# Copying the inner rows into an fp32r buffer by DMA before they are transposed

**Trace summary.** The page is one execution under the profiler, slowest core; times in us unless marked ns, Lnnn a source line. Parts: engine busy times, 40 slices in busy tenths (PEclk is TensorE's granted clock), DMA queues, the critical chain, the costliest instruction groups (busy, mean ns, idle before and its releaser), DMA issues.

```text
span 381.0 us, 9495 instructions
## 1 busy us (share of the span) xinstructions
PE 368.6 (97%) x3376; PEld 334.5 (88%) x3376; DVE 285.0 (75%) x630; ACT 155.5 (41%) x282; POOL 138.9 (36%) x114
## 2 busy tenths in 40 slices
PE   8999999999999999999999999999999999999992
PEld 6889999999999999999999556799999999999981
DVE  7799889887999897889878568798636863647440
ACT  6547303313221331331441254468525852555520
POOL 2989792831670470100004006413332233223231
PEclk9999999999999999999999999999999999999997
DMA  7996903400701520500037484798975197101011
GB/s 208 342 323 190 316 25 103 124 22 22 222 2 44 137 83 21 187 3 21 22 130 265 150 287 145 260 376 312 314 283 157 62 304 282 34 22 47 23 47 43
DMA packets 32927, 56.75 MB, mean 149 GB/s; under 512 B 3293, under 2 KB 20483, under 8 KB 32752
## 3 DMA queue, kind: packets, MB, share of 16 engines
q1 hardware_dynamic: 30576, 49.84, 40.2%
q0 software_dynamic: 2304, 6.30, 5.4%
HBM read 51.41 MB, written 5.51 MB: 149 GB/s over the span
## 4 chain that ended last, share of the span: by engine, by line
PE 85%; DVE 7%; DMA 3%; issue 2%; ACT 0%; SPq 0%; POOL 0%; DVEq 0%; POOLq 0%
PE bank L1054 16%; PE bank L940 7%; PE bank L942 6%; PE bank L941 6%; PE bank L1360 5%; PE bank L1388 5%; PE bank L1396 5%; PE bank L1392 5%; PE bank L1364 5%; PE bank L1367 5%; PE bank L1377 3%; PE bank L1289 3%; PE bank L1266 3%; DMA arena<-in_k_t 3%; PE bank L957 2%; DVE stage L1700 2%
## 5 line engine op out<-in xcount | busy, mean ns | idle before, releaser
L1054 PE MATMUL bank<-xnT_hi,parts 128*128 128x256 f32 x432 | 64.8, 286 | 0.3 <-ACT xnT_hi L728 0.2
L1700 DVE SCALAR_TENSOR_TENSOR stage<-stage 128x384 f32<-128x384 f32 x81 | 61.0, 799 | 1.3 <-DMA stage<-in_gate_rows 1.1
L1054 PEld LDWEIGHTS bank<-xnT_hi,parts 128*128 128x128 f32 x432 | 56.8, 191 | 1.6 <-ACT xnT_hi L728 0.5
L735 ACT ACTIVATE parts<-bank 128x512 fp32r<-128x512 f32 x36 | 21.4, 594 | 86.5 <-PE bank L1054 86.5
L669 POOL DMA_INDIRECT out_y<-late x14 | 20.5, 1461 | 93.1 <-DVE late L1988 93.1
L940 PE MATMUL bank<-parts 128*128 128x384 f32 x144 | 49.4, 343 | 0.3 <-DVE parts L1589 0.2
L942 PE MATMUL bank<-parts 128*128 128x384 f32 x144 | 48.2, 335 | 0.0
L941 PE MATMUL bank<-parts 128*128 128x384 f32 x144 | 48.2, 334 | 0.0
L817 ACT ACTIVATE parts<-stage (+1 forms) x32 | 46.2, 1487 | 0.9 <-DMA stage<-in_w 0.9
L1957 DVE TENSOR_TENSOR parts<-stage,parts x24 | 41.1, 1753 | 5.0 <-ACT parts L817 4.2
L1054 PE MATMUL bank<-xnT_lo,parts 128*128 128x256 f32 x216 | 37.4, 283 | 0.0
(11 more groups left out here) (258 smaller groups left out, 721.5 us busy)
## 6 DMA issues: line engine op xcount, KB each, us to landing
stage<-in_w SPq DMA_DIRECT2D x36, 768.0 KB, 7.5
stage<-in_w_ch SPq DMA_DIRECT2D x6, 768.0 KB, 9.2
arena<-in_k_t SPq DMA_DIRECT2D x12, 224.0 KB, 5.0
arena<-in_r_t SPq DMA_DIRECT2D x12, 224.0 KB, 4.2
arena<-in_v_rows SPq DMA_DIRECT2D x12, 192.0 KB, 5.1
arena<-in_k_rows SPq DMA_DIRECT2D x12, 192.0 KB, 3.7
x_rows<-stage SPq DMA_DIRECT2D x12, 192.0 KB, 1.9
arena<-in_r_rows SPq DMA_DIRECT2D x10, 192.0 KB, 3.5
```

The costliest lines, as they stand in the source:

```text
L735: act.activation(hT_hi[:, 2 * q:2 * q + 2, :].rearrange("p a t -> p (a t)"), bk[6 + q % 2][:], ACT.Relu).then_inc(h_hi_ready, 1)
L1054: mm = pe.matmul(acc, w[:, k, at], x[:, k, :], start=start and k == 0, stop=stop and k == KD - 1, skip_group_check=first and q == 0)
L1700: dve.scalar_tensor_tensor(spent[n % NSPENT], x2[t % 2], 1.0, wgr[e], ALU.mult, ALU.mult, accum_out=lg[:, t, e:e + 1]).then_inc(s_spent, 1)
```

**Old kernel.**

| what | value |
|---|---|
| median of 3 runs | 382.08 us |
| the profiled execution's own time | 382.9 us |
| its span in the profile | 381.0 us |
| TensorE matmuls (PE) busy | 368.6 us, 97% |
| VectorE (DVE) busy | 285.0 us, 75% |
| ScalarE (ACT) busy | 155.5 us, 41% |
| GpSimd (POOL) busy | 138.9 us, 36% |
| DMA moved | 56.75 MB, mean 149 GB/s |
| TensorE's share of the chain that ended last | 85% |

**Computes.**

```python
def _moe2_ref(x, w_gate, w_local, w1, w2):      # x (2, 768, 384), w1 (8, 384, 1024), w2 (8, 1024, 384)
    logits = np.einsum('bsd,de->bse', x, w_gate)
    local_gate = 1.0 / (1.0 + np.exp(-np.einsum('bsd,de->bse', x, w_local).squeeze(-1)))
    for b in range(B):
        prev_e = -1
        for s in range(S):
            fresh_e = int(np.argmax(logits[b, s]))
            e = fresh_e if s == 0 or local_gate[b, s] < 0.5 else prev_e    # prev_e is never negative here
            prev_e = e
            ...                                                          # p = softmax(logits[b, s])
            h = np.maximum(x[b, s] @ w1[e], 0.0)
            out[b, s] = p[e] * (h @ w2[e])
```

**Change tried.** From slot 1 on, ScalarE issues after each relu a DMA that copies this half of `he` into `he_r`, a buffer of the same size and of type fp32r. TensorE transposes `he_r` with the fp32r identity and waits for the copy; slot 0 is still transposed from `he` in fp32. ScalarE takes the relu of the first half of slot s+1 before the high parts of slot s, and that of the second half where both were before. `he_r` lies in the room of three tensors that are used only while the tokens are sorted.

```diff
-LATE = 9472 + 256 + 1024 - 5 * 384
+LATE = 9472 + 256 + 1024 - 5 * 384 - 3 * S
...
+        with nc.sbuf_tensor("seq", [P, 3 * S], F32) as seq:
+            pass
+        he_r = sb("he_r", [P, F2], F32R)
...
-        hot, rank, freshT = (late([S], BE) for _ in range(3))
+        hot, rank, freshT = (seq[0:BE, i * S:(i + 1) * S] for i in range(3))
...
+        he_moved = [sem(f"he_moved{half}") for half in range(2)]
...
-            def hidden_rows(s):
-                for half in range(2):
-                    act.wait_ge(he_mm, 2 * s + half + 1)
-                    if half == 0:
-                        act.wait_ge(*((heT_mm, 2 * s) if s else (heeT_mm, 2 * NEARLY)))
-                    act.activation(he[:, half * 512:(half + 1) * 512], bk[2 + half][:], ACT.Relu).then_inc(he_ready, 1)
+            def hidden_rows(s, half):
+                at = slice(half * 512, (half + 1) * 512)
+                act.wait_ge(he_mm, 2 * s + half + 1)
+                if s == 0 and half == 0:
+                    act.wait_ge(heeT_mm, 2 * NEARLY)
+                elif s == 1:
+                    act.wait_ge(heT_mm, half + 1)
+                elif s >= 2:
+                    act.wait_ge(he_moved[half], 16 * (s - 1))
+                act.activation(he[:, at], bk[2 + half][:], ACT.Relu).then_inc(he_ready, 1)
+                if s >= 1:
+                    act.wait_ge(he_ready, 2 * s + half + 1)
+                    act.wait_ge(heT_mm, 2 * s - 1 + half)
+                    act.dma_start(he_r[:, at].bitcast(F32), he[:, at]).then_inc(he_moved[half], 16)
...
             def slot(s, live):
                 if s + 2 < NSLOT:
-                    when(act, live, lambda: turned_rows(s + 2))
+                    when(act, live, lambda: (turned_rows(s + 2), hidden_rows(s + 1, 0)))
+                else:
+                    when(act, live, lambda: hidden_rows(s + 1, 0))
...
-                when(act, live, lambda: hidden_rows(s + 1))
+                when(act, live, lambda: hidden_rows(s + 1, 1))
...
                     pe.wait_ge(he_ready, 2 * s + half + 1)
                     if s >= 1:
                         pe.wait_ge(heT_ready, 2 * s + half - 1)
+                    if s >= 1:
+                        pe.wait_ge(he_moved[half], 16 * s)
                     for f in range(4):
-                        at = (4 * half + f) * P
-                        mm = pe.transpose(bk[4 + half][:, f * P:(f + 1) * P], he[:, at:at + P], ident)
+                        at, to = (4 * half + f) * P, bk[4 + half][:, f * P:(f + 1) * P]
+                        if s >= 1:
+                            mm = pe.transpose(to.bitcast(F32R), he_r[:, at:at + P], ident_r[:])
+                        else:
+                            mm = pe.transpose(to, he[:, at:at + P], ident)
                     mm.then_inc(heT_mm, 1)
```

More of the change, by code:

```diff
@@ L920, in _ @@
             turned_rows(1)
-            hidden_rows(0)
+            hidden_rows(0, 0)
+            hidden_rows(0, 1)
             act.wait_ge(rt_v, RT_TABLES)
```

**Forecast.** TensorE's own stream was taken to bound the main slots; 104 transposes x 31 ns = 3.2 us off 382.1 gave 378.9, with a few tenths lost in loaded slots: 379.1 us predicted, range 378.0 to 382.2.

**After the run.** New time over old: 1.0224, so slower.

The kernel with the change takes 390.52 us (median of 6 runs, 388.28 to 394.26), the one before 381.81 us (median of 6 runs). The ratio is 1.0224, with a 95% interval of 1.0197 to 1.0251: about 8.5 us slower, where 379.1 us was forecast. The ratio leaves out the run of 394.26 us, which lies over 1.5% above the fastest and counts as slow. The profiled execution took 390.95 us.

The account below looks back on a forecast made before the run.

Parts of the forecast that it names:

- TensorE sets the time, and eight fp32r transposes are cheaper: Main slots: only TensorE's stream moves the end; 104 inner-row transposes become 31 ns shorter each, 3.2 us saved.
- A copy takes 2 to 3 us, the second half has some 4 us, it fits with a few tenths lost: Between second-half relu and transposes, weight-rounding slots: copy of 2 to 3 us fits some 4 us, few tenths lost.
- The forecast slack of some 4 us: Tightest slots, where weights are rounded: from second-half relu (about 299.37 us) to transposes (303.40 us), some 4 us for its copy.
- The relu and the issue push the high parts of the transposed rows back by about 1 us, which just fits: On ScalarE: earlier first relu (0.5 us) plus copy issue delay heT_hi about 1 us, ended 295.65, used 296.88; just fits.
- The rival that was named: Issue holds ScalarE over 1 us or copy lands after 4 us; 0.5 us in 13 slots, 385.4 us; slower: 0.13.

Follow-up runs that it names:

- the other run without copies: Against the kernel before: relu writes the rounded fp32r buffer itself, fp32r transposes from slot 1, no copies, but the change's early first relu; 379.26 us, 0.9923.

**Why the prediction was wrong.**

The main cause of the 8.5 us is that the copy of the second half of the inner rows lands after its transposes are due, in five of 13 slots. With a copy of the same size issued at the same places and waited for by nobody, the kernel took 1.0027 of the time before instead of 1.0224: 7.5 us. Added to a version that copies only the first half, the second half's copy cost 6.9 us (0.9947 to 1.0128).

- **"TensorE sets the time, and eight fp32r transposes are cheaper": right, but mis-sized.** The prediction took 99 ns for an fp32 transpose against 68 ns for an fp32r one, 31 ns x 104 = 3.2 us; the 68 came from three transposes of gathered rows. Eight in a row took 0.64 us against 0.79, about 19 ns less each. With the fp32r transposes fed by the relu itself and no copy, the kernel took 379.7 us (0.9955), and a slot 9.33 us instead of 9.47: 1.8 us over 13 slots.
- **"A copy takes 2 to 3 us, the second half has some 4 us, it fits with a few tenths lost": this step failed.** The estimate lay between a 192 KB store (1.9 us) and a 768 KB load (7.5 us), both medians over stages with very different traffic. Of the 26 copies of 256 KB in the changed kernel, 13 took 2.3 to 2.9 us and 13 took 4.3 to 7.9 us: their median, 3.6 us, is the time of none. The five that were waited for (us):

| issued at | due after | landed after | TensorE idle |
|---|---|---|---|
| 253.57 | 3.4 | 6.1 | 2.8 |
| 264.21 | 5.0 | 5.9 | 1.1 |
| 273.66 | 6.2 | 6.7 | 0.7 |
| 283.82 | 6.2 | 6.4 | 0.4 |
| 313.32 | 6.3 | 7.9 | 1.8 |

"Due" is the time from the issue to where TensorE began to wait. The forecast slack of some 4 us was not the weak part: in four of the five there was more. These are the landings of the copies in the changed kernel where weights stream (313 to 321.4 us) and where they don't (345 to 372 us), each from its own window:

```profile
he_r<-late ACTq DMA_DIRECT2D x2, 256.0 KB, 7.1
```

```profile
he_r<-late ACTq DMA_DIRECT2D x6, 256.0 KB, 2.4
```

- The trace of before had a warning. In its window from 253.5 to 259.8 us GpSimd's gather and scatter, transfers of another kind but of similar size (each moves 128 rows), took nearly 7 us; in the changed kernel they took 4.2 and 3.6 us between 345 and 372 us, where no weights move.

```profile
stage<-in_w SPq DMA_DIRECT2D x3, 768.0 KB, 8.6
out_y<-late POOLq DMA_INDIRECT x1, 6.7
xg<-x_rows,late POOLq DMA_INDIRECT x1, 6.9
```

- **Contention, shown.** With a third or a quarter of the weight bytes of experts 2 to 7 the changed kernel took 1.0085 instead of 1.0224, and the median landing fell from 3.6 to 2.6 us. Not all came back: two waits of 2.5 us in sum were left, the longer for a copy that took 7.5 us beside transfers of GpSimd's queue. The Trainium skill's page "DMA: Bandwidth & Descriptors", section "Anatomy of one DMA", gives for a DMA issued by GpSimd a fixed 2.0 us plus the bytes at 436 GB/s, an estimate of 2.6 us for 256 KB. With the copies issued by GpSimd they landed in 2.3 us at the least, which is near it, and in 4.6 us in the median and 8.2 at most, which isn't.
- **"The relu and the issue push the high parts of the transposed rows back by about 1 us, which just fits": mis-sized.** ScalarE waits for its own relu, issues for 0.47 us and starts the high parts 1.16 us after the relu's end. The high parts started 1.3 us later than before (1.96 against 0.63 us after the start of the transposes), and TensorE waited in front of the product that uses them, up to 0.8 us in a slot. By the runs the hold, with what the copies' traffic costs by itself, came to 2.7 to 4.0 us: copies nobody waits for took 1.0027, no copies 0.9923 to 0.9955. That the issue's place matters is shown with the first half's copy alone: moved behind the high parts, it took the kernel from 0.9998 to 0.9947 and left slots of 9.37 us, where half of the gain gives 9.40.
- **The clock added to one wait.** After 1.8 us of idling at 319.6 us the granted clock was 0.67 over the next 5.2 us, a mix of 2.4 and 1.2 GHz (columns: us, then busy time of PE, PEld, DVE, ACT, POOL, clock, DMA share, GB/s).

```profile
319.60:321.40 1.80, 0.04 (x1) 0.07 (x1) 1.80 (x2) 0.64 (x2) 1.50 (x2) 1.00 1.06 409
321.40:326.60 5.20, 5.20 (x20) 4.63 (x21) 1.61 (x3) 1.49 (x3) 0.63 (x1) 0.67 1.05 389
```

From the second half's transposes to the next slot's gathered rows took 8.26 us here (321.36 to 329.62) and 6.67 us in a slot at full clock (280.52 to 287.19): 1.6 us more. The wait of 2.8 us at 257 us was not followed by a drop. The 7.5 us have this in them.

- **The rival that was named was right in kind.** It said that the issue holds ScalarE over 1 us or that the copy lands after 4 us under the weight loads, and priced this at 0.5 us in each of 13 slots, 385.4 us. Both happened, and not evenly: five slots waited 0.4 to 2.8 us for a copy, the clock fell once, and the hold came on top.

The sum, by ratios: 1.7 us gained, 2.7 lost to hold and traffic, 7.5 lost to late landings with the clock; with the other run without copies, 2.9 gained and 4.0 lost. Either comes to 8.5, and must, as the three steps lead from the kernel before to the changed one. The traces are the check: from the turn of gathered rows at 253 to 254 us to the end of the last product they take 119.8 us before, 118.0 without copies, 121.4 with copies nobody waits for and 129.3 with the change. That is 1.8 gained, 3.4 and 7.9 lost. Waits of 6.8 us and the slow stretch's 1.6 make 8.4, near the last. The net of 9.5 us is more than the 8.2 by which the profiled spans differ (389.2 and 381.0): the changed kernel starts this stretch 0.4 us later and has 5.8 us behind its last product, where the kernel before has 7.5.

Open is why a copy's packets pause altogether instead of getting a share, why ScalarE resumes 0.66 us after the issue's own 0.47 us, what share of the hold is the wait for the relu, and why the clock fell after one wait and not after a longer one.

**What to carry to other kernels.**

Before a DMA is put between two engines on the critical path, read the landing time of small transfers in the busiest window, not the median of the page, and compare it with the time from producer to consumer slot by slot. Here only the half with over 8 us of slack could take the copy; the half with 3.4 to 6.3 us in the loaded slots paid more than all transposes together could give. Put the issue behind work that others wait for, where the engine does not have to wait for its own last result: with only the first half copied, the same issue moved behind the high parts cost nearly nothing.

**What the runs showed of the hardware.**

- A 256 KB copy within SBUF on ScalarE's queue landed in 2.3 us on quiet DMA engines and in up to 7.9 us beside weight loads. In the changed kernel the copy issued at 253.57 us moved 26 packets before 254 us and none between 254 and 257 us, while SyncE's queue moved 191 to 224 packets in each us. These are the queues in 256 to 257 us and in 257 to 258 us (packets, MB, share of 16 engines); q1 is SyncE's, q10 ScalarE's.

```profile
q1 hardware_dynamic: 224, 0.38, 104.7%
```

```profile
q1 hardware_dynamic: 185, 0.28, 80.4%
q10 hardware_dynamic: 45, 0.09, 25.3%
```

- The Trainium skill's page "DMA: Bandwidth & Descriptors", section "Queues, rings and completion order", says that each DMA engine takes turns, packet by packet, between the queue rows that it has work for. By that rule the copy would have got a share in each of these microseconds if its packets stood ready; this trace shows no share, and not whether they stood ready.
- Eight fp32 transposes of 128x128 took 0.79 us and eight in fp32r 0.64 us; three in fp32r took 0.20 us (67 ns each), so here the time per transpose in a series of three was not that in a series of eight (80 ns).
- An issue on ScalarE took 0.47 us. With a wait for the relu just before it, ScalarE stood empty for 1.16 us; issued behind activations that waited for nothing of ScalarE's own, at 293.56 us while one ran, it left no gap between them.
